# Gate columns spread by TensorE, and query tables made on ScalarE

### Which function is being tuned?

```python
# q, k, v: (4, 8, 768, 64)
state = gamma[None, :, None, None] * state + np.einsum('bhd,bhe->bhde', k[:, :, t], v[:, :, t])
y[:, :, t] = scale * np.einsum('bhd,bhde->bhe', q[:, :, t], state)
...
# x: (3072, 512), w_gate: (512, 8), w1: (8, 512, 1024), w2: (8, 1024, 512)
logits = x @ w_gate
order = np.argsort(-logits.flatten())     # tokens to experts in this order, at most N / E each
out[mask] = np.maximum(x[mask] @ w1[e], 0.0) @ w2[e]
...
# w_in: (512, 2048), w_out: (2048, 512)
h = x @ w_in
g = np.maximum(h, 0.0) + np.log1p(np.exp(-np.abs(h)))
return g @ w_out
```

### What does the change do?

- One row of 16 KB holds the eight gate columns. It is loaded to partition 0, and TensorE multiplies it by a row of ones, column by column, into PSUM; ScalarE copies each result to `gate_cols`. The load of 2 MB is gone.
- Only the query table of chunk 1 is loaded. ScalarE makes those of chunks 2 to 5, each from the one before it by a factor for each partition (`per_chunk`, four more columns of `small`).
- Two groups of 20 filling matmuls after the scores of tiles 0 and 1 are gone, and the first group has 24 in place of 30.
- The mask is loaded in two halves; the order of the first loads changes; `kdec` waits for `ktab` alone; two copies of VectorE move from the start to tile 2; ScalarE's sums for tile 22 come after its copy for the gate of tile 23.

```diff
             load_qk(0)
-            e.dma_start(mask[:], c_mask.rearrange("p (a b) -> p a b", a=2)).then_inc(ld_mask, 16)
+            e.dma_start(gate_cols[0:1].rearrange("p e d -> p (e d)"), gate_c.partition_broadcast(1)).then_inc(ld_gate, 16)
+            for half in range(2):
+                e.dma_start(mask[:, half], c_mask.rearrange("p (a b) -> p a b", a=2)[:, half]).then_inc(ld_mask[half], 16)
             load_qk(1)
             load_kv(0)
-            e.dma_start(ktab[:], c_ktab.rearrange("p (a b) -> p a b", a=NCH)).then_inc(ld_const, 16)
+            e.dma_start(ktab[:], c_ktab.rearrange("p (a b) -> p a b", a=NCH)).then_inc(ld_ktab, 16)
+            e.dma_start(qtab[:, 1], c_qtab.rearrange("p (c a b) -> p c a b", c=NCH, a=NPAIR)[:, 1]).then_inc(ld_qtab, 16)
             e.dma_start(small[:], c_small).then_inc(ld_const, 16)
-            e.dma_start(gate_rows[:], gate).then_inc(ld_const, 16)
-            load_qtab(1)
             load_kv(1)
             load_qk(2)
-            load_qtab(2)
+            e.dma_start(gate_rows[:], gate).then_inc(ld_const, 16)
             load_kv(2)
...
-                    if n + RING - 1 < NCH:
-                        load_qtab(n + RING - 1)
...
-                if n == 0:
-                    e.dma_start(gate_cols[:].rearrange("p e d -> p (e d)"), gate_c.partition_broadcast(P)).then_inc(ld_gate, 16)
...
+            def spread_gate(xs):
+                w.wait_ge(ld_gate, 16)
+                for x in xs:
+                    w.wait_ge(one_row_set, 1)
+                    if x >= 2:
+                        w.wait_ge(gate_kept, x - 1)
+                    e.matmul(psum[:, Y_BANKS[1 + x % 2], :], one_row, gate_cols[0:1, x, :], start=True, stop=True).then_inc(gate_spread, 1)
+
-            keep_busy(30, Y_BANKS[2])
+            keep_busy(24, Y_BANKS[2])
+            spread_gate((0, 1))
             for n in range(NT + 3):
                 if n < NT:
                     scores(n)
                     if n < 2:
-                        keep_busy(20, Y_BANKS[2])
+                        spread_gate((2 + 2 * n, 3 + 2 * n))
                 if 1 <= n <= NT:
                     outputs(n - 1)
+                    if n == 1:
+                        spread_gate((E - 2, E - 1))
...
+            def next_table(c):
+                if c == 2:
+                    w.wait_ge(ld_qtab, 16)
+                    w.wait_ge(ld_const, 32)
+                else:
+                    w.wait_ge(qtab_made, NPAIR * (c - 2))
+                for a in range(NPAIR):
+                    e.activation(qtab[:, c, a, :], qtab[:, c - 1, a, :], ACT.Copy,
+                                 scale=per_chunk[:, a:a + 1]).then_inc(qtab_made, 1)
+            def keep_gate(x):
+                w.wait_ge(gate_spread, x + 1)
+                e.copy(gate_cols[:, x, :], psum[:, Y_BANKS[1 + x % 2], :]).then_inc(gate_kept, 1)
...
+            for x in range(E - 2):
+                keep_gate(x)
+            next_table(2)
             for n in range(NT + 3):
                 if 1 <= n <= NT:
                     keep_rows(n - 1)
+                if n == 1:
+                    keep_gate(E - 2)
+                    keep_gate(E - 1)
+                if 1 <= n <= NCH - 3:
+                    next_table(n + 2)
...
                     if m == NT - 1:
-                        w.wait_ge(ld_const, 48)
+                        keep_dots(m - 1)
                         e.mul(minus[:], ident, -1.0).then_inc(negated, 1)
...
-            w.wait_ge(ld_const, 48)
-            e.tensor_copy(before[:], small[:, at["before"][0]:at["before"][1]])
-            e.tensor_copy(lane[:], small[:, at["lane"][0]:at["lane"][1]]).then_inc(tabs_set, 1)
+            e.memset(one_row, 1.0).then_inc(one_row_set, 1)
...
+                if n == 2:
+                    w.wait_ge(ld_const, 32)
+                    e.tensor_copy(before[:], small[:, at["before"][0]:at["before"][1]])
+                    e.tensor_copy(lane[:], small[:, at["lane"][0]:at["lane"][1]]).then_inc(tabs_set, 1)
```

More of the change, by code:

```diff
@@ L47, in tables @@
     n_tile = B * n_chunk
+    per_chunk = np.repeat(gamma ** P, Dh).reshape(n_pair, 2 * Dh).T
     small = {
+        "per_chunk": per_chunk,
         "ident": np.eye(P),
@@ L168, in build @@
         GATE_ON_PE = (0, 1, NT - 1)
-        ld_mask = sem("ld_mask")
+        ld_mask = [sem(f"ld_mask{i}") for i in range(2)]
+        ld_ktab = sem("ld_ktab")
         ld_const = sem("ld_const")
         ld_gate = sem("ld_gate")
-        ld_qtab = [sem(f"ld_qtab{c}") for c in range(NCH)]
+        ld_qtab = sem("ld_qtab")
         ld_qk = [sem(f"ld_qk{i}") for i in range(RING)]
@@ L183, in build @@
         ones_set = sem("ones_set")
+        one_row_set = sem("one_row_set")
+        gate_spread = sem("gate_spread")
+        gate_kept = sem("gate_kept")
         tabs_set = sem("tabs_set")
         state_clear = sem("state_clear")
+        qtab_made = sem("qtab_made")
         decayed = sem("decayed")
@@ L247, in build @@
         ident = small[:, at["ident"][0]:at["ident"][1]]
+        per_chunk = small[:, at["per_chunk"][0]:at["per_chunk"][1]]
         prefer = small[:, at["prefer"][0]:at["prefer"][1]]
@@ L271, in build @@
         product = sbuf(attn, "product", [P, 2, D])
+        one_row = unused[0:1, 0, 0:P]
         attn.close()
@@ L496, in load_kv @@
                 e.dma_start(chunk[:, n % RING, CH // 2:CH], qkv[n, :, CH // 2:CH]).then_inc(ld_kv[n % RING], 16)
-            def load_qtab(c):
-                e.dma_start(qtab[:, c], c_qtab.rearrange("p (c a b) -> p c a b", c=NCH, a=NPAIR)[:, c]).then_inc(ld_qtab[c], 16)
             load_qk(0)
-            e.dma_start(mask[:], c_mask.rearrange("p (a b) -> p a b", a=2)).then_inc(ld_mask, 16)
+            e.dma_start(gate_cols[0:1].rearrange("p e d -> p (e d)"), gate_c.partition_broadcast(1)).then_inc(ld_gate, 16)
+            for half in range(2):
+                e.dma_start(mask[:, half], c_mask.rearrange("p (a b) -> p a b", a=2)[:, half]).then_inc(ld_mask[half], 16)
             load_qk(1)
             load_kv(0)
-            e.dma_start(ktab[:], c_ktab.rearrange("p (a b) -> p a b", a=NCH)).then_inc(ld_const, 16)
+            e.dma_start(ktab[:], c_ktab.rearrange("p (a b) -> p a b", a=NCH)).then_inc(ld_ktab, 16)
+            e.dma_start(qtab[:, 1], c_qtab.rearrange("p (c a b) -> p c a b", c=NCH, a=NPAIR)[:, 1]).then_inc(ld_qtab, 16)
             e.dma_start(small[:], c_small).then_inc(ld_const, 16)
-            e.dma_start(gate_rows[:], gate).then_inc(ld_const, 16)
-            load_qtab(1)
             load_kv(1)
             load_qk(2)
-            load_qtab(2)
+            e.dma_start(gate_rows[:], gate).then_inc(ld_const, 16)
             load_kv(2)
@@ L581, in outputs @@
                 w.wait_ge(ld_kv[n % RING], 16 * (n // RING + 1))
+                if n < 3:
+                    w.wait_ge(gate_kept, (0, E - 1, E)[n])
                 if n >= 3:
@@ L840, in keep_low, with keep_dots @@
                 e.copy(kept_half(m)[2], psum[:, kept_bank(m), :]).then_inc(kept_split, 1)
-            dots = 0
+            def next_table(c):
[10 more added lines that the diff above has]
+                e.copy(gate_cols[:, x, :], psum[:, Y_BANKS[1 + x % 2], :]).then_inc(gate_kept, 1)
+            def keep_dots(m):
+                n_dve = E - pool_experts(m)
+                for x in range(n_dve, E):
+                    i = (x - n_dve) % 2
+                    made_dots[0] += 1
+                    w.wait_ge(products, made_dots[0])
+                    e.activation(product[:, i], product[:, i], ACT.Copy, accum_out=logits[:, x, m:m + 1]).then_inc(act_dots, 1)
+            made_dots = [0]
+            for x in range(E - 2):
+                keep_gate(x)
+            next_table(2)
             for n in range(NT + 3):
@@ L860, in scalar_program @@
                         keep_high(1)
[L861 to L867, removed]
+                elif 0 <= m < NT - 2:
+                    keep_dots(m)
             def split(s, layer):
@@ L955, in vector_program @@
                     w.wait_ge(scored, n + 1)
-                    w.wait_ge(ld_mask, 16)
                     if n >= 2:
@@ L959, in vector_program @@
                     for half in range(2):
+                        w.wait_ge(ld_mask[half], 16)
                         e.tensor_tensor(score[:, n % 2, half, :], psum[:, S_BANK + 2 * (n % 2) + half, :], mask[:, half, :],
                                         ALU.mult).then_inc(masked, 1)
+                if n == 2:
+                    w.wait_ge(ld_const, 32)
+                    e.tensor_copy(before[:], small[:, at["before"][0]:at["before"][1]])
+                    e.tensor_copy(lane[:], small[:, at["lane"][0]:at["lane"][1]]).then_inc(tabs_set, 1)
                 m = n - 2
@@ L964, in vector_program @@
                     w.wait_ge(row_out, m + 1)
-                    w.wait_ge(ld_gate, 16)
+                    w.wait_ge(gate_kept, E)
                     for x in range(E - pool_experts(m)):
```

(7 more changed lines are left out.)

### What does the profiler show before the change?

How to read it: one execution, slowest core, us unless ns; L and a number is a source line. 1 busy time by engine, 2 the same in 40 slices (tenths; PEclk the granted TensorE clock), 3 DMA queues, 4 the chain that set the end, 5 groups by cost and what they waited for, 6 DMA issues and landing times.

```text
span 1039.0 us, 17048 instructions
## 1 busy us (share of the span) xinstructions
PE 1009.4 (97%) x6145; PEld 903.4 (87%) x6145; DVE 732.7 (71%) x2509; ACT 517.8 (50%) x1052; POOL 158.1 (15%) x146
## 2 busy tenths in 40 slices
PE   8999888899999999999999999999999999999997
PEld 8989844888889888988898889988998899989996
DVE  2899978877787778877887788778967643454321
ACT  1466645435453546354635453545354545453543
POOL 3799902000110001000200010001100110011001
PEclk9999989999999999999999999999999999999999
DMA  9888624510241014201420143013301341033000
GB/s 355 305 283 284 215 84 146 190 38 1 82 147 57 1 65 148 73 1 62 135 89 1 62 122 102 1 62 97 129 1 61 95 153 36 1 111 113 1 1 31
DMA packets 30276, 102.31 MB, mean 98 GB/s; under 512 B 3952, under 2 KB 4080, under 8 KB 30064
## 3 DMA queue, kind: packets, MB, share of 16 engines
q1 hardware_dynamic: 26352, 88.63, 25.6%
q0 software_dynamic: 3840, 12.59, 3.6%
HBM read 88.62 MB, written 12.58 MB: 97 GB/s over the span
## 4 chain that ended last, share of the span: by engine, by line
PE 77%; DVE 11%; ACT 4%; POOL 3%; DMA 3%; issue 2%; SPq 0%; POOLq 0%; DVEq 0%
PE psum L724 23%; PE psum L726 22%; PE psum L725 22%; PE psum L586 3%; PE psum L572 2%; POOL product L1292 2%; DVE hits L1012 1%; DVE tally L1016 1%; PE psum L593 1%; PE psum L602 1%; DVE wb_lo L1207 1%; DVE wa_lo L1204 1%; PE psum L655 1%; DMA rows_io<-x_rows,tok 1%; ACT wa_hi L876 1%
## 5 line engine op out<-in xcount | busy, mean ns | idle before, releaser
L1224 DVE SCALAR_TENSOR_TENSOR soft<-psum,soft 128x384 f32<-128x384 f32 x128 | 71.2, 557 | 129.3 <-ACT soft L905 129.0
L724 PE MATMUL psum<-mT_hi,kept 128*128 128x384 f32 x416 | 145.5, 350 | 0.0
L726 PE MATMUL psum<-mT_hi,kept 128*128 128x384 f32 x416 | 140.0, 337 | 0.0
L725 PE MATMUL psum<-mT_lo,kept 128*128 128x384 f32 x416 | 139.9, 336 | 0.0
L901 ACT ACTIVATE soft<-psum 128x384 f32<-128x384 f32 x128 | 62.9, 492 | 133.2 <-PE psum L726 133.2
L726 PE MATMUL psum<-kept,a_lo 128*128 128x512 f32 x312 | 123.6, 396 | 0.0
L725 PE MATMUL psum<-kept,a_hi 128*128 128x512 f32 x312 | 123.2, 395 | 0.0
L724 PE MATMUL psum<-kept,a_hi 128*128 128x512 f32 x312 | 121.3, 389 | 0.0
L1305 POOL DMA_INDIRECT rows_io<-x_rows,tok x24 | 25.2, 1052 | 584.6 <-DVE tok L1190 579.7
L911 ACT CAST a_hi<-soft 128x384 fp32r<-128x384 f32 x128 | 65.7, 513 | 92.8 <-DVE soft L1224 92.8
L724 PE MATMUL psum<-xT_hi,wa_hi 128*128 128x384 f32 x256 | 89.3, 349 | 1.5 <-DVE xT_lo L1197 1.4
(11 more groups left out here) (159 smaller groups left out, 2273.8 us busy)
## 6 DMA issues: line engine op xcount, KB each, us to landing
w_raw<-w_expert SPq DMA_DIRECT2D x64, 512.0 KB, 3.6
chunk<-qkv SPq DMA_DIRECT2D x48, 512.0 KB, 6.1
w_raw<-w_mlp SPq DMA_DIRECT2D x37, 512.0 KB, 3.5
x_rows<-row SPq DMA_DIRECT2D x24, 256.0 KB, 3.0
gate_cols<-gate_c SPq DMA_DIRECT2D x1, 2048.0 KB, 16.5
qtab<-c_qtab SPq DMA_DIRECT2D x5, 256.0 KB, 9.6
mask<-c_mask SPq DMA_DIRECT2D x1, 512.0 KB, 5.4
rows_io<-x_rows,tok POOLq DMA_INDIRECT x24, 3.6
```

The lines of the kernel that those rows point to most:

```text
L724: e.matmul(o, lh, rh, start=start, stop=False, skip_group_check=True)
L725: e.matmul(o, lh, rl, start=False, stop=False, skip_group_check=True)
L726: return e.matmul(o, ll, rh, start=False, stop=stop, skip_group_check=True)
L1224: e.scalar_tensor_tensor(out=q, in0=psum[:, work_bank(("step", s)), 0:CAP], scalar=0.0, in1=q, op0=ALU.max, op1=ALU.add).then_inc(soft_don ...
```

### What were the times without the change?

| what | value |
|---|---|
| median of 3 runs | 1042.61 us (1040.58 to 1045.31) |
| the profiled execution | 1040.95 us, its span 1039.0 us |
| busy share of the span | TensorE 97%, VectorE 71%, ScalarE 50%, GpSimd 15% |
| end of the logits | 131.68 + 0.26 us after the start |
| `gate_cols` load | 1 of 2048 KB, 16.5 us from issue to landing |
| `qtab` loads | 5 of 256 KB, 9.6 us (median) |
| `mask` load | 1 of 512 KB, 5.4 us |

### What was predicted before the run?

TensorE, GpSimd and VectorE, nearly gapless in the first 131.68 us, were taken as the bound, by their start and latest end. The terms +2.5 - 2.5 summed to about 0, everything behind unchanged: 1042.5 us, 1038.5 to 1046.

### Did it help?

Change in run time: +1.3%.

The changed kernel took 1055.87 us (median of 4 runs, 1055.13 to 1056.9) and the kernel before 1043.89 us on the same chip: a ratio of 1.0132, with a 95% interval of 1.0101 to 1.0163, so 10.5 to 17 us slower. The ratio is estimated from the runs and is not the quotient of the two medians, which lie 12.0 us apart; it stands for 13.8 us. The profiled execution took 1056.28 us with a span of 1054.5 us.

The account below looks back on a forecast made before the run.

Parts of the forecast that it names:

- The step that failed: TensorE at the start: first two spreads about 1.9 us each, the other six 0.95 us, 9.5 us added.
- The shift of 2 to 3 us: TensorE at the start: the scores that began at 16.47 us should begin 2 to 3 us later.
- some 3 us of old waits before the first outputs: TensorE ahead of the first outputs: some 3 us of waits vanish, set against the 9.5 us of spreads.
- The 2.5 us given back later: GpSimd's wait of 5.47 us for a query table, ended at 29.22 us, goes: worth about 2.5 us to it.
- The way to a slower end: All eight spreads at 2.07 us, the shift passing whole through VectorE: some 7 us, 1049.5 us; chance of slower 0.07.
- The fillers: TensorE at the start: two groups of 20 filling matmuls taken out, about 3.4 us less.

### Why was the prediction wrong?

The forecast was 1042.5 us (1038.5 to 1046), no change; the kernel took 1055.87 us against 1043.89 us. The main cause: the eight spreads use one row of TensorE, and such matmuls kept it busy without bringing it to its fast price. It stayed at half its speed until 39 us, so the spreads took 15.1 us at the slow price and so did all that stands between them at theirs. The scores of tile 3 began 17.6 us later than before (39.39 against 21.77 us), and the logits ended 17.8 us later. With spreads of 128 rows, 127 of them zeros, the kernel took 1045.18 us; with only those rows taken away again, 1057.72 us (two runs). That pair differs in nothing else; against the kernel before, timed beside each, the ratios are 1.0023 and 1.0141.

The spreads are not all that kept TensorE slow. With the 2 MB load put back, no spreads, and the fillers still out, it was at the slow price until 25.7 us. Of the 17.6 us in the traces, 3.9 us are there without any spread (25.70 against 21.77 us), and 13.7 us come with the one-row spreads.

- **The step that failed** was the price of the spreads and of what stands beside them: "the first two spreads at about 1.9 us each and the other six at 0.95 us", 9.5 us in all. The rows before had both prices, but the prediction took it that a busy TensorE becomes fast by itself after the first two spreads. All eight ran slow, 15.1 us, and beside them the scores of three tiles (2.08 us each, not 1.16; only tile 0's were slow before) and the outputs of two (3.67 us for the first 16 records, not 2.00). With 128 rows the same spreads took 9.6 us, close to the 9.5 us priced.
- **The shift of 2 to 3 us** forecast for the scores of tile 2 was 13.3 us (16.47 to 29.76 us). With 128 rows, where the spreads cost what was priced, it was 4.9 us (21.32 us), of which 1.2 us is a later start of the spreads. A second term was too large: the "some 3 us of old waits before the first outputs" counted as gained. TensorE's wait there was 1.24 us.
- **The 2.5 us given back later** did not come. From the scores of tile 3 to the end of the logits took 109.9 us before, 110.1 us after, 110.1 us with the load put back and 109.6 us with 128 rows. GpSimd no longer waited 5.47 us for a table, but in that stretch VectorE, GpSimd and TensorE are all full (from 80 to 100 us each was busy 19.9 to 20 of 20 us), and the wait had been beside them and not on the path. What the start loses is lost in full. The 2 MB load had cost nothing there either: the stretch is no longer with it (109.9 and 110.1 us) than without it (110.1 and 109.6 us).
- **The way to a slower end** was named: all spreads at the slow price, 7 us. It was held for unlikely, and it was too small: it slowed the spreads alone and left the scores and outputs between them fast.
- **The fillers** were counted as 3.4 us gained, no more than their time. Put back beside the one-row spreads they made TensorE fast for a few microseconds, then it fell back, and the kernel took 1060.15 us. Left out with no spreads, they left TensorE slow until 25.7 us in the traced execution, and yet cost nothing that the medians show (1042.2 against 1041.85 us).

The logits ended 17.8 us later and the traced execution 15.5 us later: what follows the logits took 904.8 us in the changed kernel's trace and 907.1 us before, which nothing here explains. The medians of that comparison lie 12.0 us apart (interval 10.5 to 17 us), but single executions of the kernel before differ by up to 6.5 us (1038.92 to 1045.39 us), and only one of each kernel was traced. Against the run without spreads the medians differ by 13.7 us (1055.87 and 1042.2 us), as much as the traces give for the spreads. The 3.9 us of that run's later start do not show in its median; its traced execution, 1044.8 us, was the slowest of its ten.

### What carries over to other kernels?

Before pricing a matmul by its columns, look how many rows it uses and whether TensorE is already at its fast price where it stands. At the start of this kernel eight matmuls of one row took 15.1 us instead of the 9.5 us priced; with 128 rows they took 9.6 us and also brought TensorE up early, which saved another 8.8 us in the matmuls between them (from the two traces that differ in the rows alone). Matmuls that only fill time may be what makes TensorE fast: ask what takes their place before they go. If a row has to be spread over partitions by TensorE early on, give the matmul all 128 rows, zeros included (1045.18 us), or leave the job to a DMA that lands before its first reader (1042.2 us). And where three engines are full behind the start, add up the start alone: what a removed wait gives to one of them in the middle is not given to the end.

### What did the runs show of the hardware?

- TensorE's two speeds, 1.2 and 2.4 GHz, show as prices that differ nearly by two: an output's 16 records 3.67 and 2.00 us, a pair of one-row spreads 3.78 and 1.98 us. In the changed kernel it was busy without a gap from 5.5 to 39 us and at the lower level all that time; it rose after 9 us of scores, outputs, state sum and transposes without a spread between them. With no spreads and no fillers it rose in the same transposes, after 20 us without a spread; so it was slow without spreads too, and these traces do not show that it stays slow just as long as one-row spreads stand there.
- The Trainium skill, on the page "TensorE: Matmul & The Clock Gate", Part 1, says "the default state is throttled, and activity releases the throttle", and counts the warm-up by the time of sustained matmuls and not by their number. The trace agrees with the first and not with the second: 33 us of sustained matmuls did not release it, where one-row matmuls stood among them, nor did the 14 us from 10.44 us on in the run without spreads; with spreads of 128 rows it was released within the scores at 10.41 us. The measurement decides: in these traces TensorE could be busy without a gap and stay at the lower level.
- Rows of zeros were enough: the 127 added rows held zeros in both operands, and TensorE rose within the scores at 10.41 us, where with one row it stayed slow until 40 us. Whether the rows of one operand alone would do was not tried.
- The granted clock of the profile can hide this. In the changed kernel the windows between 5 and 39 us all show 1.00, while an output took 3.67 us. With the fillers back, the same output took 3.68 us in a window that shows 0.50, once the clock had risen and fallen before it. In these traces the duration of a known matmul tells the level at the start of a span, and the column does not.
